# Level 0 of the linear attention of steps 2 to 5 moved from TensorE and ScalarE to elementwise products on VectorE

### What is the reference?

```python
def _attn_ref(r, k, v, w, u):                 # B, H, S, D = 4, 8, 768, 48
    state = np.zeros((B, H, D, D), dtype=np.float32)
    for t in range(S):
        kt, vt, rt, wt = (k[:, :, t], v[:, :, t], r[:, :, t], w[:, :, t])
        cur = np.einsum('bhd,bhe->bhde', u[None] * kt, vt)
        y[:, :, t] = np.einsum('bhd,bhde->bhe', rt, state + cur)
        state = wt[:, :, :, None] * state + np.einsum('bhd,bhe->bhde', kt, vt)

x = attention output as (3072 tokens, 384)
h = x @ w_in;  x = (np.maximum(h, 0) + alpha * np.minimum(h, 0)) @ w_out     # d_ff 2048
h = x @ w_in2; out = (h * np.clip(h + 3, 0, 6) / 6) @ w_out2                 # d_ff 2048
```

### What was edited?

For steps 2 to 5 TensorE's two level 0 visits, ScalarE's products of K and R with u, the loads of those copies and VectorE's masking of level 0 are taken out. In their place r, k and r of the next token are loaded a second time with tokens on partitions (rt, kt in KU's room, rn in V's room), VectorE multiplies and sums them along the 48 features, and writes the sums to A through the mask. The work stands in tiles 6 and 10 to 15 of passes 1 to 4 (NEAR_AT). The level 0 updates of K and W move to tile 12 and that of R to tile 15. The load of V waits for the sums, since rn lies in its room.

```diff
-    AT_STEP = (-5, -4, 0, 5, 7, 10, 12, 13, 14, 15, 17, 19, 23, 20, 25)
+    AT_STEP = (0, 5, 7, 10, 12, 13, 14, 15, 17, 19, 23, 20, 25)
+
+
+    def visits_of(c):
+        return STEP if c == 1 else STEP[2:]
+
+
+    NEAR_AT = {6: (("own_u", 0), ("own_u", 1)), 10: (("own", 0), ("own_sum", 0)), 11: (("own", 1), ("own_sum", 1)),
+               12: (("next_kw", 0),), 13: (("near", 0), ("near_sum", 0)), 14: (("near", 1), ("near_sum", 1)),
+               15: (("next_r", 0), ("joined", 0), ("joined", 1), ("placed", 0), ("placed", 1))}
...
-    U_AT = {N: (9, 8, 12) if N == 0 else (11, 11, 13) for N in range(NC - 1)}
+    U_AT = {0: (9, 8, 12)}
...
+                def load_kt(c, g):
+                    sp.wait_ge(kv_filled, 2 * (c - 1) + g + 1)
+                    sp.dma_start(kt_of(g), kt_in[c - 2][:, g * P * D:(g + 1) * P * D]).then_inc(loaded_kt[g], 16)
+
+                def load_rt(c, g):
+                    if c > 2:
+                        sp.wait_ge(own_summed, near_at(c - 1, g))
+                    sp.dma_start(rt[:, g], rt_in[c - 2][:, g * P * D:(g + 1) * P * D]).then_inc(loaded_rt[g], 16)
+
+                def load_rn(c, g):
+                    sp.wait_ge(ya_filled, 2 * (c - 1) + g + 1)
+                    sp.wait_ge(kv_filled, 2 * (c - 1) + g + 1)
+                    sp.dma_start(rn_of(g), rn_in[c - 2][:, g * P * D:(g + 1) * P * D]).then_inc(loaded_rn[g], 16)
...
                 for N in range(1, N1 - 1):
                     c = N + 1
                     if c < NC:
                         for g in BOTH:
+                            load_rt(c, g)
+                        for g in BOTH:
                             load_k(c, g)
                         for g in BOTH:
-                            load_ku(c, g)
+                            load_kt(c, g)
                             load_w(c, g)
                     if N in MOVED:
-                        if c < NC:
-                            load_ru(c, 0)
                         move_y(N, 0)
                         read_x(N, 0)
                         move_y(N, 1)
-                        if c < NC:
-                            load_ru(c, 1)
+                    if c < NC:
+                        load_rn(c, 0)
+                    if N in MOVED:
                         read_x(N, 1)
...
+                    if c < NC:
+                        load_rn(c, 1)
                         for g in BOTH:
-                            load_ru(c, g)
+                            load_r(c, g)
+                        for g in BOTH:
                             load_v(c, g)
-                            load_r(c, g)
...
+                def near_terms(c, task, g):
+                    j = near_at(c, g)
+                    if task == "own_u":
...
+                        rows = rt[:, g].rearrange("p (m e) -> p m e", m=2)
+                        nc.vector.tensor_tensor(rows, rows, ub[:].unsqueeze(1).to_broadcast([128, 2, 2 * NQ * D]),
+                                                ALU.mult).then_inc(own_u, 1)
+                    elif task == "own":
...
+                        nc.vector.tensor_tensor(rt[:, g], rt[:, g], kt_of(g), ALU.mult).then_inc(own_made, 1)
+                    elif task == "own_sum":
+                        dve.wait_ge(own_made, j)
+                        nc.vector.tensor_reduce(out=own[:, g, :, 0], in_=rt[:, g].rearrange("p (q e) -> p q e", e=D),
+                                                op=ALU.add, axis=mybir.AxisListType.X).then_inc(own_summed, 1)
+                    elif task == "near":
+                        dve.wait_ge(loaded_rn[g], 16 * (c - 1))
+                        nc.vector.tensor_tensor(rn_of(g), rn_of(g), kt_of(g), ALU.mult).then_inc(near_made, 1)
+                    elif task == "near_sum":
+                        dve.wait_ge(near_made, j)
+                        nc.vector.tensor_reduce(out=near[:, g], in_=rn_of(g).rearrange("p (q e) -> p q e", e=D),
+                                                op=ALU.add, axis=mybir.AxisListType.X).then_inc(near_summed, 1)
+                    elif task == "joined":
...
+                        nc.vector.scalar_tensor_tensor(out=own[:, g, :, 1], in0=own[:, g, :, 0], scalar=odd[:, 0:1], in1=near[:, g],
+                                                       op0=ALU.mult, op1=ALU.add).then_inc(near_joined, 1)
+                    elif task == "placed":
+                        dve.wait_ge(near_joined, j)
+                        dve.wait_ge(ya_filled, 2 * (c - 1) + g + 1)
+                        mask = masks[:, 0:TB].rearrange("p (m x) -> p m x", x=2).unsqueeze(1).to_broadcast([128, P, TB // 2, 2])
+                        nc.vector.tensor_tensor(A[:, 8 * g:8 * g + 8].rearrange("p q a (m x) -> p (q a) m x", x=2), mask,
+                                                own[:, g].unsqueeze(2).to_broadcast([128, P, TB // 2, 2]), ALU.mult).then_inc(masked, 2)
+                    elif task == "next_kw":
+                        next_k(c, 0, BOTH)
+                        next_w(c, 0, BOTH)
+                    else:
+                        next_r(c, 0, BOTH)
...
                         for c, x in tile_visits(N, f):
                             after(c, x)
+                        if 1 <= N < NC - 1:
+                            for task, g in NEAR_AT.get(f, ()):
+                                near_terms(N + 1, task, g)
```

More of the change, by code:

```diff
@@ L4, with attention_then_two_mlps @@
 from concourse import mybir
-def attention_then_two_mlps(nc, r, k, w, v, u, masks_in, eye, w1, w2, alpha, y_mid, x1, out):
+def attention_then_two_mlps(nc, r, k, w, v, u, masks_in, eye, w1, w2, alpha, kt_in, rt_in, rn_in, ub_in, odd_in, y_mid, x1, out):
     f32 = mybir.dt.float32
@@ L38, in attention_then_two_mlps, with near_at @@
     AT_SECOND = (-8, -6, 0, 4, 8, 11, 13, 14, 15, 16, 19, 21, 22, 24, 25)
-    AT_STEP = (-5, -4, 0, 5, 7, 10, 12, 13, 14, 15, 17, 19, 23, 20, 25)
+    AT_STEP = (0, 5, 7, 10, 12, 13, 14, 15, 17, 19, 23, 20, 25)
[4 more added lines that the diff above has]
+               15: (("next_r", 0), ("joined", 0), ("joined", 1), ("placed", 0), ("placed", 1))}
+    def near_at(c, g):
+        return 2 * (c - 2) + g + 1
     def turned_by_pe(c):
@@ L58, in attention_then_two_mlps @@
     for c in range(1, NC):
-        for x, at in zip(STEP, AT_SECOND if c == 1 else AT_STEP):
+        for x, at in zip(visits_of(c), AT_SECOND if c == 1 else AT_STEP):
             SLOTS.setdefault((c, at) if at >= 0 else (c - 1, at + 2 * NT), []).append((c, x))
@@ L91, in scored_at @@
     def scored_at(c, l, g):
+        if c > 1:
+            return 4 * LV + 2 * (LV - 1) * (c - 2) + 2 * l
         return 2 * LV * c + g + 1 if c and l == 0 else leveled(c, l, g)
@@ L136, in attention_then_two_mlps @@
         y_written, x_read = sem("y_written"), [sem("x_read_0"), sem("x_read_1")]
+        loaded_kt, loaded_rt, loaded_rn = ([sem(f"loaded_{n}_{g}") for g in BOTH] for n in ("kt", "rt", "rn"))
+        loaded_ub, loaded_odd = sem("loaded_ub"), sem("loaded_odd")
+        own_u, own_made, own_summed = sem("own_u"), sem("own_made"), sem("own_summed")
+        near_made, near_summed, near_joined = sem("near_made"), sem("near_summed"), sem("near_joined")
         xh_ready, xl_ready = sem("xh_ready"), sem("xl_ready")
@@ L179, in attention_then_two_mlps @@
             x32 = sbuf(attention, "x32", [128, KW, 256])
+            rt = sbuf(attention, "rt", [128, 2, P * D])
+            ub = sbuf(attention, "ub", [128, 2 * NQ * D])
+            odd = sbuf(attention, "odd", [128, 1])
+            own = sbuf(attention, "own", [128, 2, P, 2])
+            near = sbuf(attention, "near", [128, 2, P])
             masks = sbuf(attention, "masks", [128, TB + 4 * TB // 2])
@@ L238, in x_cols, with kt_of, rn_of @@
             return x[c % 2][:, :, (2 * g + n) * C:(2 * g + n + 1) * C]
+        def kt_of(g):
+            return KU[:, g * TOK // 2:g * TOK // 2 + P * D]
+        def rn_of(g):
+            return V[:, 8 * g:8 * g + 8].rearrange("p q e -> p (q e)")
         def moved_x(g):
@@ L315, in load_v @@
                         sp.wait_ge(kv_filled, 2 * (c - 1) + g + 1)
+                    if c > 1:
+                        sp.wait_ge(near_summed, near_at(c, g))
                     load(V[:], v[c].rearrange("p (q e) -> p q e", q=P)[:, 8 * g:8 * g + 8], c, g, loaded_v)
@@ L391, in _ @@
                 load_r(1, 1)
+                sp.dma_start(ub[:], ub_in).then_inc(loaded_ub, 16)
+                sp.dma_start(odd[:], odd_in).then_inc(loaded_odd, 16)
                 for N in range(1, N1 - 1):
@@ L405, in _ @@
                         move_y(N, 1)
-                        if c < NC:
-                            load_ru(c, 1)
+                    if c < NC:
+                        load_rn(c, 0)
+                    if N in MOVED:
                         read_x(N, 1)
-                        if c < NC:
-                            for g in BOTH:
-                                load_r(c, g)
-                                load_v(c, g)
```

(41 more changed lines are left out.)

### What did one profiled run look like?

The page is one execution under the profiler, slowest core; times in us unless marked ns, Lnnn a source line. Parts: engine busy times, 40 slices in busy tenths (PEclk is TensorE's granted clock), DMA queues, the critical chain, the costliest instruction groups (busy, mean ns, idle before and its releaser), DMA issues.

```text
span 948.5 us, 23711 instructions
## 1 busy us (share of the span) xinstructions
PE 929.1 (98%) x10660; PEld 777.4 (82%) x10660; DVE 581.3 (61%) x887; ACT 315.8 (33%) x612; POOL 49.6 (5%) x38
## 2 busy tenths in 40 slices
PE   7989999999999999999999999999999999999998
PEld 5879888888888887888888888888888888888887
DVE  6877958756765876488456884545445444445443
ACT  5665452435154334524332321222122212212211
POOL 0000000000000000000007740000000000000000
PEclk7999999999999999999999999999999999999999
DMA  7891070045016303600134230010010100000000
GB/s 188 232 231 46 10 223 36 4 154 145 34 45 192 96 3 115 181 35 3 37 103 152 94 117 1 0 68 1 1 67 1 66 1 1 34 1 0 34 1 34
DMA packets 28885, 66.06 MB, mean 70 GB/s; under 512 B 3088, under 2 KB 12816, under 8 KB 28784
## 3 DMA queue, kind: packets, MB, share of 16 engines
q1 hardware_dynamic: 28784, 64.54, 22.5%
HBM read 51.95 MB, written 12.58 MB: 68 GB/s over the span
## 4 chain that ended last, share of the span: by engine, by line
PE 86%; DMA 1%; ACT 1%; DVE 0%; issue 0%; DVEq 0%; ACTq 0%
PE banks L1127 39%; PE banks L1143 38%; PE banks L1000 4%; PE banks L1050 2%; PE banks L1027 1%; PE banks L1013 1%; DMA A<-in_r_dram 1%; PE banks L1161 0%; ACT A L536 0%; ACT Yt L556 0%; DVE A L749 0%; DVE S L785 0%; DVE S L787 0%; ACT A L472 0%; PE banks L1083 0%
## 5 line engine op out<-in xcount | busy, mean ns | idle before, releaser
L1143 PE MATMUL banks<-gh,wsp 128*128 128x512 f32 (+1 forms) x1236 | 394.0, 376 | 1.4 <-issue 1.2
L1143 PEld LDWEIGHTS banks<-gh,wsp 128*128 128x128 f32 x1236 | 228.1, 188 | 43.7 <-issue 1.4
L1143 PE MATMUL banks<-gl,wsp 128*128 128x512 f32 (+1 forms) x618 | 230.4, 373 | 0.0
L874 DVE SCALAR_TENSOR_TENSOR pos<-pos,banks 128x512 f32<-128x512 f32 x96 | 66.1, 688 | 174.9 <-ACT pos L621 174.9
L621 ACT ACTIVATE pos<-banks,three 128x512 f32<-128x512 f32 x96 | 66.3, 690 | 286.8 <-PE banks L1127 286.8
L1127 PE MATMUL banks<-xh_even,wsp 128*128 128x512 f32 (+1 forms) x672 | 153.5, 364 | 0.2 <-DVE wsp L850 0.2
L1127 PE MATMUL banks<-xh_odd,wsp 128*128 128x512 f32 x576 | 147.8, 392 | 0.0
L858 DVE SCALAR_TENSOR_TENSOR pos<-neg,minus_slopes,pos 128x512 f32<-128x512 f32 (+1 forms) x112 | 78.5, 701 | 97.1 <-ACT pos L612 96.9
L1143 PEld LDWEIGHTS banks<-gl,wsp 128*128 128x128 f32 x618 | 116.4, 188 | 19.6
L1127 PEld LDWEIGHTS banks<-xh_even,wsp 128*128 128x128 f32 x672 | 114.2, 188 | 19.9 <-DVE wsp L850 0.4
L1127 PEld LDWEIGHTS banks<-xh_odd,wsp 128*128 128x128 f32 x576 | 107.0, 188 | 22.3
(11 more groups left out here) (88 smaller groups left out, 640.5 us busy)
## 6 DMA issues: line engine op xcount, KB each, us to landing
stage<-in_w_dram SPq DMA_DIRECT2D x32, 384.0 KB, 3.5
K<-in_k_dram SPq DMA_DIRECT2D x12, 448.0 KB, 3.8
W<-in_w_dram SPq DMA_DIRECT2D x12, 448.0 KB, 4.0
R<-in_r_dram SPq DMA_DIRECT2D x12, 448.0 KB, 7.6
KU<-in_k_dram SPq DMA_DIRECT2D x11, 448.0 KB, 4.1
A<-in_r_dram SPq DMA_DIRECT2D x11, 448.0 KB, 4.6
V<-in_v_dram SPq DMA_DIRECT2D x12, 384.0 KB, 7.6
xin<-x_dram SPq DMA_DIRECT2D x6, 768.0 KB, 5.0
```

The source lines that it names most:

```text
L874: nc.vector.scalar_tensor_tensor(out=pos[:, j], in0=pos[:, j], scalar=6.0, in1=psum[i % HR], op0=ALU.min, op1=ALU.mult).then_inc(g_ready, 1)
L1143: last = nc.tensor.matmul(psum[YBANK + window][:, 0:n], w_[a][:, window * 128:(window + 1) * 128], g_[b], start=(f == 0 and j == 0), stop= ...
```

### How fast was the old version?

| | before |
|---|---|
| time, median of 3 runs | 951.68 us (949.32 to 952.13) |
| the profiled execution's own time | 950.4 us |
| its span | 948.5 us |
| mean granted TensorE clock | 0.993 |
| TensorE busy (matmul) | 929.1 us, 98% |
| VectorE busy | 581.3 us, 61% |
| ScalarE busy | 315.8 us, 33% |
| share of TensorE in the chain that ended last | 86% |
| DMA traffic | 66.06 MB, mean 70 GB/s |

### Faster or slower?

The kernel now needs 1.0% more time.

| | before | after |
|---|---|---|
| time, median | 950.95 us (949.32 to 952.13, 4 runs) | 961.17 us (958.14 to 962.56, 4 runs) |
| the profiled execution's own time | 950.4 us | 958.14 us |
| its span | 948.5 us | 956.2 us |
| mean granted TensorE clock | 0.993 | 0.982 (0.977 to 0.980 in the three other runs) |

The ratio is 1.0104, with a 95% interval of 1.0075 to 1.0134: the change makes the kernel slower by about 10 us, and the time lies outside the forecast range. The profiled execution is the fastest of the four; the slower ones have still lower clocks.

A forecast was written before the change was run, and what follows sets the result against it. TensorE was taken to bound passes 1 to 4. Keeping 2.7 us in three passes and losing 1 us in pass 1 gave a gain of 1.7 to 2 us: 949.7 us, between 944.5 and 954.5.

The forecast's parts named there:

- TensorE is spared 2.6 us of visits a pass, 10.5 us in all: Passes 1 to 4 on TensorE: without two level 0 visits a pass, about 2.6 us less each, 10.5 us in all.
- The sums along 48 features take about as long as products: Added sums on VectorE: each of 768 elements estimated like a product of that size, 0.96 us.
- From its last subtraction for the low part of x in a pass: End of a pass on VectorE: no idle time from 309.75 us on; the chain ends near 324.8, copy before at 322.54.
- TensorE then waits 1.7 us in each of three passes, and pass 1 loses 1 us against before: TensorE's third window of the next result waits for VectorE's copy: some 1.7 us in three passes; pass 1 loses 1 us.
- So 0.9 us a pass is kept, in three passes 2.7 us: What TensorE keeps of the removed visits after its wait: 0.9 us in three passes; total gain 1.7 to 2 us.
- The strongest way to slower: Slow sums or broadcast products, or late shifted rows: 1.5 us more a pass, 956 us; chance of slower 0.19.

### Why was the prediction wrong?

The cause of the slower time, shown by the runs: **VectorE's copy of the third result window out of PSUM stands behind the added sums and placing at the end of passes 1 to 4, TensorE waits 9.4 us for it, and behind two of the four waits in the profiled execution its clock is halved for 6.8 us, which takes another 3.4 us each.** With the copy moved ahead of joining and placing the sums, and nothing else changed, the kernel took 941.75 us in place of 961.17 (and in place of 951.29 for the kernel before, run beside it).

- *TensorE is spared 2.6 us of visits a pass, 10.5 us in all.* Right. With the copy moved ahead nothing waits in pass 3, and the way from the level 1 visit of pass 2 to that of pass 3 fell from 86.30 to 83.67 us, that is by 2.63.
- *The sums along 48 features take about as long as products.* Right: a sum of 768 elements took 0.95 us, as the product did, and placing both groups 2.36 us.
- *From its last subtraction for the low part of x in a pass (what x lacks in its rounded form) VectorE has no idle time, and the copy ends some 15.1 us after that operation's start.* Right: 15.2 us in pass 3, from 317.06 to 332.23.
- *TensorE then waits 1.7 us in each of three passes, and pass 1 loses 1 us against before.* The forecast waits add up to 8.7 us (three of 1.7 and, in pass 1, 2.6 of gain given up and 1 more). Measured: 3.97, 2.12, 1.04 and 2.26 us, 9.4 in all. The chain on VectorE is as long in passes 3 and 4; it starts when the low part does, which in pass 3 followed without idle time and in pass 4 waited 1.13 us for ScalarE.
- *So 0.9 us a pass is kept, in three passes 2.7 us, for a gain of 1.7 to 2 us in all.* This is the step that failed. It closes the sum at the end of the wait, as if TensorE went on at full speed. The term left out is the clock: the two falls cost 6.8 us. With the waits as measured and no such falls the sum would have given a gain of about 1 us, inside the forecast range of 944.5 to 954.5 us. For the profiled span: 10.5 us less for the visits, 9.4 more for the waits, 6.8 more for the clock, together 5.7 us longer. The rest of the 7.7 us measured is 0.7 us from pass 0 (its copy stood at 88.47 us in place of 87.80), about 0.9 us of one gap at 367 us that no recorded event ends, and 0.4 us not assigned.
- *The strongest way to slower: slow sums, slow products with broadcast operands, or rows that land late.* It did not happen. With the sums cut to a trifle and all loads kept, the kernel took 941.21 us, against 941.75 with full sums and an early copy.

The waits are shown as the origin of the falls, not merely beside them. Seven plain products put ahead of the same copy in the kernel before, which had all its visits, made TensorE wait 15.3 us in four waits, and the clock fell around the end of each one, for 982.49 us in all (one run). With the copy moved ahead in the changed kernel, the clock stayed at 1.00 where the passes end. The Trainium skill, page "TensorE: Matmul & The Clock Gate", section "HAM oscillation — how this bites in real kernels", describes a kernel whose TensorE waits for data between groups of matmuls and starts each group at the lower clock. The traces here agree in part, for a wait on another engine: 0.50 was granted behind two of four waits after the change and behind four of four with the seven products.

Does this hold for the other executions too? An estimate of what the clock took from each is its span times what its mean clock lacks of 1. The median of this is 19.7 us for the changed kernel, 9.5 us for the kernel before and 8.9 us with the copy first. So in the medians the change costs some 10 us of clock, and moving the copy gives back 10.8 us of clock and 8.0 us of waits, together 18.8 of the 19.4 us measured. Part of such a difference can be chance, as the half clock in the first 35 us alone took 6.8 to 10.2 us from the five profiled executions.

What stays open: a wait of 2.12 us was followed by half clock and one of 2.26 us was not, and no run tells them apart. With the copy first there was even a fall in pass 0, at 71.6 us, behind gaps of only 0.78 and 0.66 us; in the changed kernel a wait of 0.8 us at the same place was followed by no fall. Three of the four executions of the changed kernel had a lower clock (0.977 to 0.980) than the profiled one (0.982), which would fit one more fall or longer ones; where they had it isn't shown.

### What carries over to other kernels?

When work is moved from the engine that bounds to one with idle time, sum up the receiving engine between the last input it waits for and the next thing the bounding engine needs from it, and put that short, needed operation (here a copy of 0.7 us) ahead of the moved work: this order alone was worth 19 us here (961.17 against 941.75). When such a sum ends in a wait of TensorE, don't stop at the wait: look whether the clock falls in the existing traces after a wait, and add what it costs as a case of its own with a chance. Here that term was nearly three quarters of the waits themselves (6.8 of 9.4 us).

### What did the runs show of the hardware?

- The granted clock fell around the end of the wait, not at its start: in the changed kernel TensorE stood still from about 151 to 154.95 us at 1.00, and had 0.50 from 156 on; in pass 1 with the seven products it fell about a microsecond before TensorE resumed at 157.13. It then stayed at 0.50 for 6.8 us in both cases of the changed kernel though TensorE was busy in all of it, and with the seven products for 6.8 us in one case and about 10 us in three. So the cost of a fall was 3.4 to 5.1 us of full speed, more than the 2.12 us of the wait that preceded one of them.
- A sum along 48 elements of 128x768 float32 took 0.95 us on VectorE, as long as a product of that size, and a product with both operands broadcast (128x1024) took 1.2 us (two in 2.36), as the plain one did (1.22).
